# Router logits on the vector engine, with split projection weights streamed through a ring

## What was changed

In chunks 0 to 4 the logits are formed on VectorE: for each of 16 router columns one multiply-and-sum over the 512 features of the output tile, against a copy of the router weights held by every partition (`wr_all`, 32 KiB a partition). These copies are made by turning the router weights once on TensorE, storing them to DRAM and reading them back as a broadcast. Chunk 5 keeps `turn_y` and `logits` on TensorE. `wr_all` lies where blocks 0 to 3 of the split weights lay; the split weights of blocks 0 to 7 are stored to DRAM once made; from chunk 1 on they are read back in every chunk, 1 MB a block, through four slots (`stream`). The projection weights are laid out and loaded by blocks of 128 columns, and the loads of the router weights and of blocks 10 and 11 stand elsewhere in the queue.

```diff
+        wr_all = Region(64 * KIB, RING_W * 8 * KIB).place("wr_all", [P, 2 * E, D])
         h_hi, h_lo, h_raw = Region(160 * KIB, 36 * KIB).split("h", [P, FB, CH])
+        wr_turned = Region(193 * KIB, 2 * KIB).place("wr_turned", [2 * E, D])
...
-            def load_weight(g, i):
-                if g == 3:
+            def load_weight(f):
+                if f >= 10:
                     sp.wait_ge(attn_ready, 12)
-                w = (w_gate, w_val)[i][:, CH * g:CH * g + CH]
-                sp.dma_start(w_raw[:, g, 2 + i, :, :], w.rearrange("(k p) f -> p k f", p=P)).then_inc(weight_in[g], 16)
+                for i in range(2):
+                    w = (w_gate, w_val)[i][:, P * f:P * f + P]
+                    sp.dma_start(w_raw[:, f, 2 + i, :, :], w.rearrange("(k p) f -> p k f", p=P)).then_inc(weight_in[f // 3], 16)
+
+            def stream(f):
+                sp.dma_start(w_sb[:, RING_W + f % RING_W, :, :, :].bitcast(F32).rearrange("p a k c -> p (a k c)"), w_split[f]
+                             ).then_inc(streamed[f % RING_W], 16)
...
             load_unit(3)
             load_decay(3)
-            load_weight(0, 1)
+            sp.dma_start(wr[:, :, 0:E], r_gate).then_inc(small_in[0], 16)
+            sp.dma_start(wr[:, :, E:2 * E], r_noise).then_inc(small_in[1], 16)
+            load_weight(1)
+            load_weight(2)
...
             load_unit(9)
-            load_weight(2, 1)
-            for u in range(10, 15):
+            load_weight(7)
+            load_weight(8)
+            load_unit(10)
+            load_weight(9)
+            for u in range(11, 15):
                 load_unit(u)
-            load_weight(3, 0)
-            load_weight(3, 1)
+            sp.wait_ge(val_ready, RING_W)
+            sp.wait_ge(split_stored[0], 16 * RING_W)
+            sp.wait_ge(wr_rows_stored, 16)
+            sp.dma_start(wr_all[:, :, :], r_rows.rearrange("(a e) d -> a e d", a=1).to_broadcast([P, 2 * E, D])
+                         ).then_inc(wr_all_in, 16)
+            load_weight(10)
+            load_weight(11)
             load_unit(15)
...
+            sp.wait_ge(split_stored[1], 16 * RING_W)
+            with sp.Fori(0, NCH - 1) as c:
+                for f in range(RING_W):
+                    sp.wait_ge(val_ready, FB * c + RING_W + f + 1)
+                    stream(f)
+                sp.wait_ge(val_ready, FB * c + FB)
+                load_x(c + 1)
+                for f in range(RING_W, STREAMED):
+                    sp.wait_ge(val_ready, FB * c + FB + f % RING_W + 1)
+                    stream(f)
...
+            def home(f):
+                return f if f >= STREAMED else RING_W + f % RING_W
+
             def gate(f):
-                project(GATE[f % 2], f, G_HI, G_LO).then_inc(gate_ready, 1)
+                project(GATE[f % 2], home(f), G_HI, G_LO).then_inc(gate_ready, 1)
 
             def val(f):
-                project(VAL[f % 2], f, V_HI, V_LO).then_inc(val_ready, 1)
+                project(VAL[f % 2], home(f), V_HI, V_LO).then_inc(val_ready, 1)
+
+            def turn_wr():
+                pe.wait_ge(small_in[0], 16)
+                pe.wait_ge(small_in[1], 16)
+                pe.wait_ge(const_in["cst"], 16)
+                for k in range(KB):
+                    mm = pe.matmul(VAL[0][0:2 * E, P * k:P * k + P], wr[:, k, :], ident, start=True, stop=True)
+                mm.then_inc(wr_rows_ready, 1)
...
             def mlp(c, prev, last=False):
                 pe.wait_ge(x_lo_ready, c)
                 for f in range(FB):
+                    if f < STREAMED:
+                        pe.wait_ge(streamed[f % RING_W], 32 * prev + 16 * (f // RING_W + 1))
                     pe.wait_ge(sig_ready, FB * prev + FB + f - 1)
                     gate(f)
                     pe.wait_ge(h_ready, FB * prev + FB + f - 1)
                     val(f)
-                    if f == 0:
-                        turn_y(prev, 2)
-                    if f == 1:
-                        logits(prev, 2)
-                    if f == 6:
+                    if f == 7:
                         positions(prev)
                 output(c, last=last)
 
                         mm = mm3(Y[j % 2][:, :], h_hi[:, f, t], h_lo[:, f, t], wo_hi[:, f, :], wo_lo[:, f, :],
                                  f == 0, f == FB - 1)
 
-                        if j and f == 3:
+                        if last and j and f == 3:
                             turn_y(c, j - 1)
-                        if j and f == 9:
+                        if last and j and f == 9:
                             logits(c, j - 1)
                         if last and (j, f) == (0, 6):
                             filled()
...
+            def wr_rows_out():
+                act.wait_ge(wr_rows_ready, 1)
+                act.copy(wr_turned[:, :], bank[2][0:2 * E, :]).then_inc(wr_rows_copied, 1)
+                act.wait_ge(wr_rows_copied, 1)
+                act.dma_start(r_rows, wr_turned[:, :]).then_inc(wr_rows_stored, 16)
...
                 y_copy(c, 0)
-                yT_copy(c, 0)
                 if not last:
                     x_round(c + 1)
                 if last:
+                    yT_copy(0)
                     for k in range(KB):
                         w1_round(0, k)
                 y_copy(c, 1)
                 if last:
                     act.wait_ge(val_ready, FB * NCH)
                     xt_round(0, 0)
-                yT_copy(c, 1)
-                if last:
+                    yT_copy(1)
                     xt_round(0, 1)
                     xt_round(0, 2)
                 y_copy(c, 2)
...
+            def logits(c, j, columns, first=False):
+                if 0 in columns:
+                    dve.wait_ge(y_copied, TJ * c + j + 1)
+                for e in columns:
+                    n = 2 * E * j + e
+                    if not first or n >= 2:
+                        dve.wait_ge(logit_step, 2 * E * TJ * c + n - 1)
+                    spent = (yT[:, :, :].rearrange("p k t -> p (k t)"), bank[6][:, :])[n % 2]
+                    dve.tensor_tensor_reduce(spent, yt[:, j, 0:D], wr_all[:, e, :], 1.0, 0.0, ALU.mult, ALU.add,
+                                             lg[:, j, e:e + 1]).then_inc(logit_step, 1)
+
+            def router(c, step, at, er=cst[:, C_ER:C_ER + E], last=False):
...
                 if step == 0:
-                    dve.wait_ge(logit_ready, TJ * c + TJ)
-                    link(dve.tensor_copy(lg[:, :, :].rearrange("p j e -> p (j e)"), bank[7][:, 0:TJ * 2 * E]))
+                    if last:
+                        dve.wait_ge(logit_ready, TJ)
+                        link(dve.tensor_copy(lg[:, :, :].rearrange("p j e -> p (j e)"), bank[7][:, 0:TJ * 2 * E]))
+                    else:
+                        logits(c, TJ - 1, LAST_COLUMNS)
+                        dve.wait_ge(logit_step, 2 * E * TJ * c + 2 * E * TJ)
+                        at[0] += 1
+                        dve.sem_inc(router_step, 1)
...
+            COLUMNS = (range(0, 5), range(5, 9), range(9, 13))
+            LAST_COLUMNS = range(13, 2 * E)
+
             def mlp(c, prev, last=False):
                 at = [0]
                 for f in range(FB):
+                    if f < 3:
+                        logits(prev, TJ - 1, COLUMNS[f])
                     dve.wait_ge(sig_ready, FB * c + f + 1)
                     dve.wait_ge(val_ready, FB * c + f + 1)
                     tt(h_raw[:, f, :], bank[2 + f % 2][:, 0:CH], sig[f % 2][:, :], ALU.mult).then_inc(h_ready, 1)
                     if f:
                         h_rest(c, f - 1)
-                    if 2 <= f < 8:
-                        router(prev, f - 2, at)
+                    if 3 <= f < 9:
+                        router(prev, f - 3, at)
                 h_rest(c, FB - 1)
                 if not last:
                     x_rest(c + 1)
+                    logits(c, 0, range(2 * E))
+                    logits(c, 1, range(2 * E))
...
+            def store_split(f):
+                pool.wait_ge(weight_lo_ready, 2 * f + 2)
+                pool.dma_start(w_split[f], w_sb[:, f, :, :, :].bitcast(F32).rearrange("p a k c -> p (a k c)")
+                               ).then_inc(split_stored[f // RING_W], 16)
```

More of the change, by code:

```diff
@@ L43 @@
 OUT_ROWS = N + P
+RING_W = 4
+STREAMED = 2 * RING_W
 C_ID, C_TRI, C_ONE = 0, P, 2 * P
@@ L87, in program @@
         rows = nc.dram_tensor("rows_scratch", (E * REGION, ROW), F32, kind="Internal").ap()
+        w_split = nc.dram_tensor("w_split", (STREAMED, P, 4 * KB * P), F32, kind="Internal").ap()
+        r_rows = nc.dram_tensor("r_rows", (2 * E, D), F32, kind="Internal").ap()
         def sem(name):
@@ L144, in program @@
         x_hi, x_lo, x_raw = Region(52 * KIB, 12 * KIB).split("x", [P, KB, CH])
-        w_sb = Region(64 * KIB, 96 * KIB).place("w_sb", [P, 4, 4, KB, CH], F32R)
-        w_raw = nc.alloc_sbuf_tensor_at("w_raw", [P, 4, 4, KB, CH], F32, offset=base + 64 * KIB)
```

(107 more changed lines are left out.)

## The program it belongs to

```python
scores = scale * np.matmul(q, k.transpose(0, 1, 3, 2))
ret = scores * Dmat[None, :, :, :]          # Dmat: gamma ** (i - j) for i >= j
x = np.matmul(ret, v)                       # -> (2304, 512)

gate = 1.0 / (1.0 + np.exp(-(x @ moe_w_gate)))   # 512 x 1536
val = x @ moe_w_val
x = gate * val @ moe_w_out                        # -> (2304, 512)

logits = x @ w_gate                               # 512 x 8
noise_scale = np.log1p(np.exp(x @ w_noise))       # 512 x 8
noisy_logits = logits + noise_scale * noise
# two largest of 8 per token, softmax over them, then per expert e:
#   out[mask] += weight * (np.maximum(x[mask] @ w1[e], 0) @ w2[e])
```

## Baseline

| | us |
|---|---|
| median of 3 runs | 1010.87 |
| lowest, highest | 1010.17, 1010.93 |
| span of the profiled execution | 1008.5 |
| TensorE busy (98%) | 987.1 |
| VectorE busy (39%) | 389.9 |
| ScalarE busy (33%) | 332.9 |
| GpSimd busy (18%) | 180.1 |
| share of TensorE in the chain that ended last | 96% |

### Profiler output for the unedited kernel

One profiled execution on the slowest core, in us unless ns is written; L12 is line 12 of the kernel. 1 busy time (PEld: TensorE's weight loads), 2 busy tenths in 40 slices (PEclk: granted clock), 3 DMA queues, 4 the chain that ended last, 5 costly groups with the idle time before them and its releaser, 6 DMA issues.

```text
span 1008.5 us, 15342 instructions
## 1 busy us (share of the span) xinstructions
PE 987.1 (98%) x6108; PEld 907.6 (90%) x6108; DVE 389.9 (39%) x956; ACT 332.9 (33%) x572; POOL 180.1 (18%) x162
## 2 busy tenths in 40 slices
PE   6999999999999999999999999999999999999995
PEld 5888989999998998998998999989898989898994
DVE  4455441411320420330234556727272644536320
ACT  1332332511512511521433434425243433333320
POOL 2765440010020020020020311120102011111102
PEclk9999999999999999999999999999999999999998
DMA  8986389520020020010018187264645546351402
GB/s 290 337 281 192 132 260 301 173 95 1 0 94 0 0 94 0 0 71 23 1 64 275 61 148 235 43 215 103 176 95 123 148 115 156 105 135 22 114 12 41
DMA packets 74953, 119.24 MB, mean 118 GB/s; under 512 B 14160, under 2 KB 43216, under 8 KB 73744
## 3 DMA queue, kind: packets, MB, share of 16 engines
q1 hardware_dynamic: 60160, 79.23, 25.6%
q0 software_dynamic: 12432, 35.29, 14.4%
q10 hardware_dynamic: 2304, 3.93, 1.0%
HBM read 89.78 MB, written 41.33 MB: 130 GB/s over the span
## 4 chain that ended last, share of the span: by engine, by line
PE 96%; SPq 1%; DMA 1%; issue 0%; POOLq 0%; ACT 0%; DVE 0%; ACTq 0%
PE bank L531 30%; PE bank L533 29%; PE bank L532 29%; PE bank L543 2%; PE bank L609 1%; PE bank L579 1%; PE bank L588 1%; PE bank L564 1%; DMA qk_in<-kT 1%; PE bank L601 1%; DMA result<-y_out,idx 1%; PE bank L581 1%; SPq L392 0%; SPq L384 0%; SPq L395 0%
## 5 line engine op out<-in xcount | busy, mean ns | idle before, releaser
L531 PE MATMUL bank<-x_hi,w_sb 128*128 128x384 f32 x576 | 195.4, 339 | 0.2 <-DVE x_lo L1042 0.2
L533 PE MATMUL bank<-x_hi,w_sb 128*128 128x384 f32 x576 | 192.8, 335 | 0.0
L532 PE MATMUL bank<-x_lo,w_sb 128*128 128x384 f32 x576 | 192.6, 334 | 0.0
L1042 DVE TENSOR_TENSOR h_raw<-bank,sig 128x384 f32<-128x384 f32 x64 | 35.7, 557 | 241.5 <-PE bank L533 241.5
L1485 POOL DMA_INDIRECT result<-y_out,idx x40 | 63.2, 1580 | 359.4 <-ACT y_out L952 251.7
L1468 POOL DMA_INDIRECT rows_scratch<-yt,slot_i x36 | 38.6, 1073 | 396.0 <-DVE slot_i L1150 386.9
L531 PEld LDWEIGHTS bank<-x_hi,w_sb 128*128 128x128 f32 x576 | 108.2, 188 | 1.2 <-issue 0.3
L532 PEld LDWEIGHTS bank<-x_lo,w_sb 128*128 128x128 f32 x576 | 108.2, 188 | 0.2
L533 PEld LDWEIGHTS bank<-x_hi,w_sb 128*128 128x128 f32 x576 | 108.1, 188 | 0.0
L531 PE MATMUL bank<-wo_hi,h_hi 128*128 128x512 f32 x216 | 86.5, 400 | 0.0
L531 PE MATMUL bank<-xa_hi,w_hi 128*128 128x384 f32 x256 | 85.8, 335 | 0.0
(11 more groups left out here) (156 smaller groups left out, 1786.1 us busy)
## 6 DMA issues: line engine op xcount, KB each, us to landing
w_in<-w SPq DMA_DIRECT2D x8, 2048.0 KB, 9.0
w_raw<-w SPq DMA_DIRECT2D x32, 512.0 KB
rows_scratch<-pads POOLq DMA_DIRECT2D x8, 1290.0 KB, 24.8
xa_in<-rows_scratch SPq DMA_DIRECT2D x32, 192.0 KB
result<-zeros POOLq DMA_DIRECT2D x1, 4864.0 KB, 50.1
qk_in<-qT SPq DMA_DIRECT2D x16, 288.0 KB, 3.8
qk_in<-kT SPq DMA_DIRECT2D x16, 288.0 KB, 4.6
kv_in<-kn SPq DMA_DIRECT2D x16, 256.0 KB, 4.7
```

Source lines behind the costliest of these rows:

```text
L531: pe.matmul(o, a_hi, b_hi, start=first, stop=False)
L532: pe.matmul(o, a_hi, b_lo, start=False, stop=False)
L533: return pe.matmul(o, a_lo, b_hi, start=False, stop=last)
L1042: return dve.tensor_tensor(o, a, b, op)
```

## On the chip

Run time went up by 0.98%.

| | us |
|---|---|
| before, median of 4 runs | 1010.72 (1010.17 to 1010.93) |
| changed, median of 4 runs | 1021.02 (1017.92 to 1021.39) |
| ratio changed to before | 1.0098, 95% interval 1.0085 to 1.0111 |
| predicted | 998 (988 to 1013), faster |

What follows compares the result with a forecast made beforehand. The prediction took the tensor engine to bound the kernel (busy 98% of the span). Its terms, -21 + 0.5 + 7 + 3, gave about -11 us; it stated 998 us, range 988 to 1013 us.

Steps and rivals of the forecast that it cites:

- -21 + 0.5 + 7 + 3: Turns and logits off the tensor engine -21 us, turning router weights once 0.5, waits for sums 7, late loads 3.
- The forecast's rival: On the vector engine, multiply-and-sums take 1.1 us each, the wait before block 2 grows to about 18 us, about 1080 us; slower 0.16.
- the term of 3 us for late loads: Added stores, broadcast and streamed loads make loads late at 92 to 106 and 150 to 165 us: 3 us.
- the term of 7 us for the sums: 37 sums between x_lo and the next chunk's first product: tensor engine waits 1 to 2 us per chunk, five chunks.
- the share is already 0.75: DMA share before the change from 92 to 106 us, where unit 15 and the last weights load.
- it is full at 1.03: DMA share before the change from 150 to 165 us; the prediction saw room later.

## Looking back

### Why the prediction was wrong

Forecast was 998 us, 1.3% faster than before; measured was 1021.02 us, 1.0% slower (ratio 1.0098, 1.0085 to 1.0111). The forecast's own sum (-21 + 0.5 + 7 + 3, about -11 us) gives 1000 us, 2 us above the 998 us that it stated; no term accounts for the difference.

**What held.** The forecast said that TensorE is the bottleneck, that a turn and a set of logits hold it about 1.4 us per output tile, and that removing 15 of them is worth 21 us. Each steady chunk, with three tiles, became 3.6 us shorter (75.43 instead of 79.07 us from chunk 1 to 2) with a wait of 0.2 us in it, so 1.3 us per tile and, at that rate, 19 us in 15 tiles. It put the multiply-and-sum, for which no row existed, at 0.60 to 0.70 us; successive ones start 0.61 us apart. It also found the right place of danger: 37 of the sums stand between x_lo (the low half of the next chunk's split input) and `h_raw`, the first product of the next chunk. In the steady chunks they fit with 0.2 us of waiting where 1 to 2 us had been forecast. The forecast's rival, a multiply-and-sum at half the rate (1.1 us each), fell. The Trainium skill has a sentence near it ("Vector Engine (DVE) Microarchitecture Reference", section "Points that are easy to get wrong"): the scalar-tensor-tensor form with two SBUF sources that are not bf16 runs at half throughput; the operation here is recorded under another name, has two such sources too and records 0.69 us for 512 elements. A plain tensor-tensor of that size records the same 0.69 us, so the trace shows no halving between the two.

**The step that failed** is the term of 3 us for late loads, and with it a condition of the term of 7 us for the sums: that x_lo is ready in every chunk as soon as VectorE is. The first was read as a share of bytes ("the share is already 0.75", "it is full at 1.03"), and not as an order: who stands behind whom in one queue and in one engine's instruction stream. In the profiled execution the two came to 26 us at the start, where the forecast had 3 us and one chunk's share of 7 us: attention ended 14.5 us later, and the interval from the first output copy of chunk 0 to that of chunk 1 was 7.8 us longer where it should have been 3.6 us shorter (14.5 + 7.8 + 3.6 = 25.9). The loss has three parts; the first two are told by the medians of the runs that removed them.

1. *Unit 15 behind the broadcast, 9.7 us.* The 4 MB broadcast of the router weights was put into the sync engine's queue just ahead of the last weights and unit 15, the last attention unit. The issue of that unit's first transfer took 8.34 us instead of 0.34 us, TensorE waited 7.0 us for its kT (the unit's transposed K), and then ran at half clock (20 score matmuls in 2.49 us instead of 1.42). With only the broadcast issued behind unit 15, and every byte kept, attention ended at 125.53 instead of 133.70 us and the kernel took 1011.33 instead of 1021.02 us. Leaving out 7 of the 8 MB of stores instead, with the broadcast where it was, shortened the wait to 2.7 us and brought 6.4 us: bytes have a share in the wait, but the order alone takes it away. The Trainium skill says in "DMA: Bandwidth & Descriptors", section "Queues, rings and completion order", that descriptors of one queue are consumed in ring order on each DMA engine; the trace fits that, since the four weight loads right behind the broadcast landed about 14 to 16 us after their issue, and about 5 us after it once they stood ahead. The wait of TensorE itself came from the held issue: kT landed 4.9 us after its own issue, which began at 112.94 us.

2. *The sums behind x_lo in VectorE's order, 10.6 us.* At the end of chunk 0 VectorE first makes x_lo of chunk 1, then the sums of chunk 0. x, the raw input of chunk 1, lands 16 to 20 us after its issue in this one place (the median of its five loads is 4.5 us), beside the prefill of the expert regions (padding rows and zeros written to DRAM) and at a DMA share of 1.02; it took 16.6 us before the change too, and TensorE waited only 0.2 us, elsewhere, for an x_lo. (That the prefill is what makes it late was not tried by a run.) Now VectorE idled 16.8 us for x with the sums waiting behind it, and the first product of chunk 1 came so late that TensorE stood 10.2 us and then started at half clock. Issuing x ahead of the streamed blocks gained only 3.3 us by itself. Putting the sums of one output tile ahead of x_lo, with x as late as ever, took the kernel, with the broadcast already moved, from 1011.33 to 1000.7 us; TensorE's wait there fell to 1.7 us.

3. *The start of attention, about 6 us, open.* With the broadcast moved, attention still ended 6.4 us later than before (125.53 against 119.16 us), and 4.4 us of the loss stand already at unit 4. In the first 35 us of the changed kernel TensorE waits 4.6 us for the kT of unit 4, and that unit's last copy comes at 46.59 instead of 42.16 us. Issuing unit 4 sooner moved the wait to later units (1001.58 against 1000.7 us), and leaving out 7 of the 8 MB of stores did not bring unit 4 forward (48.28 us). In the kernel before, loading the weights in 512-byte rows alone changed nothing (ratio 0.9998), and loading the router weights early cost 1.3 us of attention (ratio 1.0008, 0.9997 to 1.0019). Whether both together, with the new order of weights and units, make the loss was not tried. Unit 4 can be made late by the form of the loads alone: with each weight load of the kernel before split into 48, 48 and 32 partitions, which the change does not do, its last copy came at 49.93 us in the profiled execution, and the kernel took 0.26% longer.

**The main cause of the measured outcome** is thus that two pieces of the change stood in the wrong order: with the broadcast behind the last unit and one tile's sums ahead of x_lo the same work takes 1000.7 us, 1.0% faster than before (ratio 0.99, 0.9884 to 0.9917); the two changes of order made 20.3 us of difference. That this is near the 998 us of the forecast is partly luck: the gain was 2 us smaller, the waits for the sums came to 3.2 us instead of 7, and the start lost 6.4 us instead of 3. The streaming of 8 MB per chunk, which is most of the new traffic, cost little: no wait of TensorE for a streamed block stands in the trace, and the first four blocks cost about 3 us by standing ahead of x (3.3 us in one pair of runs, 3.5 us in another).

### What to carry to other kernels

In this kernel a bulk transfer that is needed late belongs behind the small ones that are needed soon, although the share of DMA time suggested room; in another, when a diff adds transfers, read the queue line by line and ask of each what now stands behind it. The same holds for an engine's instruction stream: before work is added to an idle engine, list which waits in its stream were harmless only because nothing stood behind them (here x, which took 16.6 us to land in the kernel before, with VectorE idle). And price such a change in its first and last stages by themselves: steady chunks gave the forecast gain while the start lost more than all of it.

### What the runs showed of the hardware

- A multiply-and-sum of 512 fp32 elements with two SBUF inputs starts every 0.61 us, and the read of its accumulator (0.08 to 0.14 us) starts together with the next one; the 37 of them in a row took 0.61 us each with their reads.
- A wait can cost more than its length: 10.2 us of standing still were followed by matmuls 0.32 us apart instead of 0.17 us, with a granted clock of 0.50 (1.2 of 2.4 GHz) from 195 to 198 us. "TensorE: Matmul & The Clock Gate" of the Trainium skill, section "What's actually happening", says that an idle TensorE falls to 1.2 GHz and that activity releases it; the windows agree, with 0.50 while it stood (190 to 195 us), 0.50 in its first 3 us of work and 0.99 from 198 us on.
- The issue of one transfer of 288 KB held the sync engine for 8.34 us behind 4 MB and four weight loads; behind the four weight loads alone, issued ahead of the 4 MB, it took 0.34 us.
- Each 768 KB weight load issued as three loads of 48, 48 and 32 partitions made the kernel before 0.26% slower (0.07 to 0.45%); issued as three loads of all 128 partitions with shorter rows it cost nothing that the runs can show (ratio 0.9998, 0.9981 to 1.0014). The reason stays open.
